# Attention output computed transposed, with DMA placing the result for the layers behind it

## The diff under test

- `intra` and `inter` swap their operands: values [128 x 41] and state [40 x 41] are the stationary side, probabilities and queries the moving side of 128 columns. The output is [1 + 40 rows, heads x tokens], batch 0 on partitions 0 to 40 and batch 1 on 64 to 104; the denominator is row 0.
- ScalarE takes the absolute value of the denominators and copies the output out of PSUM, and one DMA for each batch spreads the denominator row over 40 partitions.
- The output gate is loaded by chunk in the same layout. ScalarE takes exp(-o), GpSimd adds 1, and VectorE computes max(n, 1) * (1 + exp(-o)), its reciprocal over 1024 columns, and the product with the output.
- The result is split in high and low parts in that layout, and 12 DMAs a chunk (16 partitions x 8 heads x 128 tokens, or 8 partitions) put it in `xs`. The rows of the first MLP's weights are reordered on the host to match. `transpose_x0`, `x0_high` and `x0_low` are gone.
- `qk` and `ea` are loaded in two parts without their padding rows. The scratch stores go from SyncE's to ScalarE's queue, the order of the loads at the start is changed, and the output gate is no longer loaded at once. The probabilities are made in two instructions a chunk instead of four.

```diff
             def load_qk(c):
-                sp.dma_start(qk[:, c % 2], qk_d[c]).then_inc(qk_in[c % 2], 16)
+                for b in range(B):
+                    sp.dma_start(qk[64 * b:64 * b + D, c % 2], qk_d[c, b]).then_inc(qk_in[c % 2], 16)
+            def store_x(c, parts):
...
+                        for kc in range(2):
+                            sp.dma_start(xs[:, 3 * part + kc, cols].bitcast(F32),
+                                         src[d0 + 16 * kc:d0 + 16 * (kc + 1)].bitcast(F32)).then_inc(x_in[g], 16)
+                        sp.dma_start(xs[64 * part:64 * (part + 1), 2, cols].bitcast(F32),
+                                     src[d0 + 32:d0 + D].bitcast(F32)).then_inc(x_in[g], 16)
...
             load_qk(0)
-            load_tok(0)
-            sp.wait_ge(acum_done, 1)
-            sp.dma_start(a_scratch[0], a_cum[:, FIRST]).then_inc(a_out[0], 16)
             sp.wait_ge(a_out[0], 16)
             load_a(0)
+            load_tok(0)
             load_qk(1)
-            sp.wait_ge(acum_done, 2)
-            sp.dma_start(a_scratch[1:NCH]...).then_inc(a_out[1], 16)
-            load_tok(1)
             sp.wait_ge(a_out[1], 16)
             load_a(1)
-            sp.dma_start(o_sig[:], o_d).then_inc(o_in, 16)
-            sp.wait_ge(ea_done, 1)
-            sp.dma_start(ea_scratch[1:NCH]...).then_inc(ea_out, 16)
+            sp.wait_ge(ea_out, 16)
+            sp.wait_ge(pads_cleared, 2)
+            load_ea(1)
+            load_tok(1)
+            sp.wait_ge(og_cleared, 1)
+            load_og(0)
             load_raw(0)
+            load_og(1)
             load_raw(1)
-            sp.wait_ge(ea_out, 16)
-            load_ea(1)
             for c in range(2, NCH):
-                sp.wait_ge(prob_done, UNITS * (c - 1))
+                sp.wait_ge(prob_done, 2 * (c - 1))
                 load_a(c)
...
                 load_raw(c)
+                if c > 2:
+                    sp.wait_ge(xlo_done, c - 2)
+                    store_x(c - 3, (0, 1))
+                sp.wait_ge(scale_done, c - 1)
+                load_og(c)
...
+            def take_y(c):                                  # ScalarE
+                for hb in range(2):
...
+                    nc.scalar.activation(nabs[0:65, hs], banks[0:65, Y + hb, :]..., ACT.Abs)
...
+                    nc.scalar.activation(ysb[:, 1 - c % 2, hs], banks[0:YR, Y + hb, :]..., ACT.Identity)
+                act.wait_ge(abs_done, 2 * c + 2)
+                if c > 0:
+                    act.wait_ge(x_done, c)
...
+                for b in range(B):
+                    act.dma_start(nbc[64 * b + 1:64 * b + DV],
+                                  nabs[64 * b:64 * b + 1].unsqueeze(1).to_broadcast([1, D, H, L])).then_inc(nbc_in, 16)
...
-            weights(2)
-            weights(3)
-            weights(4)
...
+            for c in range(NCH):
+                gate_exp(c)
+                take_y(c)
+                if c > 0:
+                    x_high(c - 1)
+                if c < NCH - 2:
+                    weights(c + 2)
...
+            def scale_y(c):                                 # VectorE, in place of finish_chunk
+                dve.wait_ge(nbc_in, 32 * (c + 1))
+                dve.wait_ge(oone_done, c + 1)
+                nc.vector.scalar_tensor_tensor(out=nbc[:], in0=nbc[:], scalar=1.0, in1=og[:, c % 2],
+                                               op0=ALU.max, op1=ALU.mult).then_inc(scale_done, 1)
...
+                nc.vector.reciprocal(nbc[:], nbc[:]).then_inc(recip_done, 1)
...
+                nc.vector.tensor_tensor(ysb[:, 1 - c % 2], ysb[:, 1 - c % 2], nbc[:], ALU.mult).then_inc(x_done, 1)
...
             for c in range(NCH):
                 if c < NCH - 1:
                     probs(c + 1, 0)
...
+                    probs(c + 1, 1)
                     next_state(c)
...
-                finish_chunk(c)
+                if c > 1:
+                    x_low(c - 2)
+                if c > 0:
+                    scale_y(c - 1)
...
+                    if not before and j == 0:               # in the first MLP group
+                        x_low(NCH - 2)
+                        scale_y(NCH - 1)
...
-                        ins = nc.tensor.matmul(banks[:, Y + b, h * DV:(h + 1) * DV], qs[r, c % 2, h], state[r, h],
+                        ins = nc.tensor.matmul(y_of(b, h), state[r, h], qs[r, c % 2, h],
...
-                                               prob[:, c % 2, u, x * L:(x + 1) * L], v_tok(c % 2)[:, n],
+                            ins = nc.tensor.matmul(y_of(b, HU * hb + x), v_tok(c % 2)[:, n],
+                                                   prob[:, c % 2, 2 * hb + b, x * L:(x + 1) * L],
...
                 if G.layer == 0:
-                    pe.wait_ge(xs_ready, KC * (G.g + 1))
+                    pe.wait_ge(x_in[G.g], XDMAS * 16)
```

More of the change, by code:

```diff
@@ L15 @@
 NCH = S // L
-DV = D + 2
+DV = D + 1
 DM = H * D
@@ L32 @@
 HU = H // 2
-QKR = 112
 SR = 64 + D
+YR = 64 + DV
 LOW = 5
+XDMAS = 24
 TOKW = BH * D + BH * DV
@@ L75, in build @@
         banks = ctx.enter_context(nc.psum_tensor("banks", [P, 8, 512], F32))
[L78 to L81, removed]
+        ends = ExitStack()
+        xhi = sb(ends, "x_high", [YR, H, L], F32R)
+        xlo = sb(ends, "x_low", [YR, H, L], F32R)
+        nabs = sb(ends, "n_abs", [SR, H, L])
+        ysb = sb(ends, "y_out", [YR, 2, H, L])
+        nbc = sb(ends, "n_spread", [YR, H, L])
+        og = sb(ends, "o_gates", [YR, 2, H, L])
+        ends.close()
         gate_steps = ExitStack()
@@ L121, in build @@
         ea_in = [sem(f"ea_in{n}") for n in range(2)]
-        o_in = sem("o_in")
+        og_in = [sem(f"og_in{n}") for n in range(2)]
+        nbc_in = sem("nbc_in")
+        x_in = [sem(f"x_in{g}") for g in range(NG)]
         a_out = [sem(f"a_out{n}") for n in range(2)]
@@ L128, in build @@
         cleared = sem("cleared")
+        pads_cleared = sem("pads_cleared")
+        og_cleared = sem("og_cleared")
+        spread_cleared = sem("spread_cleared")
         step = sem("step")
@@ L227, in load_qk, with load_og @@
             def load_qk(c):
-                sp.dma_start(qk[:, c % 2], qk_d[c]).then_inc(qk_in[c % 2], 16)
+                for b in range(B):
+                    sp.dma_start(qk[64 * b:64 * b + D, c % 2], qk_d[c, b]).then_inc(qk_in[c % 2], 16)
+            def load_og(c):
+                for b in range(B):
+                    sp.dma_start(og[64 * b + 1:64 * b + DV, c % 2], og_d[c, b]).then_inc(og_in[c % 2], 16)
+            def store_x(c, parts):
+                g, cc = divmod(c, 2)
+                for b in range(B):
+                    t0 = g * TG + (2 * cc + b) * L
+                    cols = slice(t0, t0 + L)
+                    d0 = 64 * b + 1
+                    for part in parts:
+                        src = xlo if part else xhi
+                        for kc in range(2):
[3 more added lines that the diff above has]
+                                     src[d0 + 32:d0 + D].bitcast(F32)).then_inc(x_in[g], 16)
             def load_tok(c):
@@ L286, in _ @@
                 load_raw(c)
-            for j in range(NCH, NT1 + NT2):
+                if c > 2:
[3 more added lines that the diff above has]
+                load_og(c)
+            for c in range(NCH - 3, NCH):
+                if c == NCH - 1:
+                    load_raw(NCH)
+                    load_raw(NCH + 1)
+                sp.wait_ge(xlo_done, c + 1)
+                store_x(c, (0, 1))
+            for j in range(NCH + 2, NT1 + NT2):
                 load_raw(j)
@@ L349, in _ @@
                 q_scaled(c)
+                gate_plus_one(c - 1)
                 split_tile1(c - 1)
-            pool.wait_ge(x0_ready, 2 * NCH)
+            gate_plus_one(NCH - 1)
+            pool.wait_ge(y_done, 2 * NCH)
             for j in range(LOW, NT1):
                 split_tile1(j)
-            pool.wait_ge(xt_ready, KC * NG)
+            for g in range(NG):
+                pool.wait_ge(x_in[g], XDMAS * 16)
             for j in range(NT2):
@@ L368, in _ @@
             nc.scalar.activation(rows[ROW_WST:ROW_WST + BH, FIRST], a_dec[:, FIRST], ACT.Exp).then_inc(wst_done, 1)
+            act.wait_ge(acum_done, 2)
+            act.dma_start(a_scratch[1:NCH].rearrange("c h t -> h c t"), chunks(a_cum[:, REST])).then_inc(a_out[1], 16)
+            nc.scalar.activation(ea_rows[:, REST], a_cum[:, REST], ACT.Exp).then_inc(ea_done, 1)
+            act.wait_ge(ea_done, 1)
+            act.dma_start(ea_scratch[1:NCH].rearrange("c h t -> h c t"), chunks(ea_rows[:, REST])).then_inc(ea_out, 16)
             def weights(c):
@@ L377, in weights, with gate_exp, x_high @@
                     ins.then_inc(exp_done, 1)
[L379 to L384, removed]
+            def take_y(c):
+                for hb in range(2):
+                    hs = slice(HU * hb, HU * (hb + 1))
+                    act.wait_ge(y_done, 2 * c + hb + 1)
+                    if hb == 0 and c > 0:
+                        act.wait_ge(nbc_in, 32 * c)
```

(39 more changed lines are left out.)

160 lines of the change are left out of this document (62 added, 98 removed).

## The program it belongs to

```python
for t in range(S):                        # B, H, S, D = 2, 8, 768, 40
    m_new = np.maximum(f_gate + m, i_gate)
    f_stab, i_stab = np.exp(f_gate + m - m_new), np.exp(i_gate - m_new)
    C = f_stab * C + i_stab * einsum('bhd,bhe->bhde', vt, kt)
    n = f_stab * n + i_stab * kt
    h_tilde = einsum('bhde,bhe->bhd', C, qt)
    denom = np.maximum(np.abs((n * qt).sum()), 1.0)
    y[:, :, t] = sigmoid(o_gate) * h_tilde / denom
x = y.transpose(0, 2, 1, 3).reshape(1536, 320)
x = ((x @ w_a) * (x @ w_b)) @ w_out       # 320 -> 1536 -> 320
h = x @ w_in                              # 320 -> 2048
out = maximum(0.01 * h, h) @ w_out2       # 2048 -> 320
```

## The kernel as it stood

| what | value |
|---|---|
| time, median of 3 runs | 519.3 us (517.52 to 520.04) |
| the profiled execution's own time / its span | 517.12 us / 515.4 us |
| TensorE busy, span | 469.3 us (91%) |
| VectorE / ScalarE / GpSimd busy | 178.0 / 145.0 / 119.2 us |
| TensorE busy in 0 to 20, 20 to 40, 40 to 60, 60 to 80 us | 5.38, 11.05, 15.50, 10.85 us |
| TensorE busy in 80 to 100, 100 to 120, 120 to 140 us | 19.91, 17.51, 17.37 us |
| DMA share of the same seven stretches | 0.76, 0.95, 0.82, 0.62, 0.54, 0.33, 0.00 |
| the first matmul of the MLPs starts at | 137.69 us |
| ScalarE's exponential of 128x128 (L375), 96 of them | 386 ns each |
| granted TensorE clock | full in every slice |

### Profiler output for the unedited kernel

How to read it: one execution, slowest core, us unless ns; L and a number is a source line. 1 busy time by engine, 2 the same in 40 slices (tenths; PEclk the granted TensorE clock), 3 DMA queues, 4 the chain that set the end, 5 groups by cost and what they waited for, 6 DMA issues and landing times.

```text
span 515.4 us, 6763 instructions
## 1 busy us (share of the span) xinstructions
PE 469.3 (91%) x2750; PEld 424.1 (82%) x2750; DVE 178.0 (35%) x304; ACT 145.0 (28%) x301; POOL 119.2 (23%) x86
## 2 busy tenths in 40 slices
PE   2545938987999999999999999999999999999997
PEld 2535938977988888888888888889899998999986
DVE  8332313262143522422322422353343433333333
ACT  1754340300031212311213212252233332332322
POOL 3245460740199800000000354450000000000000
PEclk9999999999999999999999999999999999999999
DMA  6999570830033400000000122200000100010001
GB/s 203 338 285 284 161 208 22 268 141 0 1 121 125 119 23 1 0 1 0 2 0 1 49 65 61 81 29 1 1 0 1 52 2 1 1 52 0 1 0 52
DMA packets 10895, 35.46 MB, mean 69 GB/s; under 512 B 1168, under 2 KB 2880, under 8 KB 10064
## 3 DMA queue, kind: packets, MB, share of 16 engines
q1 hardware_dynamic: 10864, 35.03, 22.0%
HBM read 32.96 MB, written 2.06 MB: 68 GB/s over the span
## 4 chain that ended last, share of the span: by engine, by line
PE 85%; DMA 7%; DVE 4%; ACT 1%; SPq 1%; issue 0%; DVEq 0%; ACTq 0%
PE banks L735 43%; PE banks L756 28%; PE banks L693 7%; PE banks L681 3%; DMA qk_buf<-qk 2%; DMA ea_scratch<-ea_rows 2%; PE banks L656 1%; DMA weights<-a_scratch 1%; PE banks L705 1%; DMA a_scratch<-a_cum 1%; ACT weights L375 1%; DVE o_scaled L550 1%; PE banks L769 1%; DVE a_dec L483 1%; PE banks L670 0%; DVE x_parts L515 0%
## 5 line engine op out<-in xcount | busy, mean ns | idle before, releaser
L405 ACT ACTIVATE a_copy<-banks 128x512 f32<-128x512 f32 x84 | 50.3, 599 | 286.6 <-PE banks L735 286.6
L735 PE MATMUL banks<-x_parts,w_slots_high 128*128 128x512 f32 x504 | 122.1, 391 | 0.0
L735 PEld LDWEIGHTS banks<-x_parts,w_slots_high 128*128 128x128 f32 x504 | 92.9, 188 | 17.4
L735 PE MATMUL banks<-x_parts,w_slots_low 128*128 128x512 f32 x360 | 88.7, 396 | 0.0
L735 PEld LDWEIGHTS banks<-x_parts,w_slots_low 128*128 128x128 f32 x360 | 67.3, 191 | 13.0
L756 PE MATMUL banks<-w_slots_high,hidden_high 128*128 128x320 f32 x336 | 74.5, 309 | 0.3 <-DVE hidden_low L594 0.3
L583 DVE TENSOR_TENSOR hidden<-banks,a_copy 128x512 f32<-128x512 f32 x36 | 24.9, 692 | 136.4 <-ACT a_copy L405 136.4
L586 DVE SCALAR_TENSOR_TENSOR hidden<-banks,a_copy 128x512 f32<-128x512 f32 x48 | 33.2, 691 | 107.6 <-ACT a_copy L405 107.6
L594 DVE TENSOR_TENSOR hidden_low<-hidden,hidden_high 128x512 fp32r<-128x512 f32 x84 | 62.0, 738 | 0.1
L756 PEld LDWEIGHTS banks<-w_slots_high,hidden_high 128*128 128x128 f32 x336 | 57.8, 188 | 3.7 <-DVE hidden_low L594 0.6
L756 PE MATMUL banks<-w_slots_low,hidden_high 128*128 128x320 f32 x240 | 53.1, 308 | 0.0
(11 more groups left out here) (74 smaller groups left out, 400.0 us busy)
## 6 DMA issues: line engine op xcount, KB each, us to landing
w_raw<-w SPq DMA_DIRECT2D x12, 544.0 KB, 4.6
weights<-a_scratch SPq DMA_DIRECT2D x12, 512.0 KB, 6.9
w_raw<-w SPq DMA_DIRECT2D x16, 352.0 KB, 2.8
qk_buf<-qk SPq DMA_DIRECT2D x6, 896.0 KB, 11.3
tok_buf<-tok SPq DMA_DIRECT2D x6, 656.0 KB, 5.0
ea_cols<-ea_scratch SPq DMA_DIRECT2D x10, 256.0 KB, 9.8
o_sigmoid<-og SPq DMA_DIRECT2D x1, 1920.0 KB, 10.4
out<-x SPq DMA_DIRECT2D x6, 320.0 KB, 2.4
```

Source lines behind the costliest of these rows:

```text
L405: act.activation(acp[:, j % 2], banks[:, 2 * (j % 2), :], ACT.Identity).then_inc(copy_done, 1)
L735: ins = nc.tensor.matmul(out, lhs, rhs, start=(n == 0), stop=(n == len(pairs) - 1))
```

## Timing with the edit

Change in run time: +10.1%.

The changed kernel takes 570.91 us (median of 4 runs, 568.01 to 574.27) against 518.41 us for the kernel before (4 runs, 517.5 to 520.04). The ratio is 1.1011, 95% interval 1.0939 to 1.1084. The profiled execution took 568.01 us, its span is 566.3 us.

What follows compares the result with a forecast made beforehand. VectorE and the transfer queue were to take over from TensorE, and a serial tail to put the first output projection at 154 to 162 us; about 7 us added to 519.3 us gave 526 us, 8 times in 10 between 508 and 541 us.

Steps and rivals of the forecast that it cites:

- TensorE's gain: Attention: 3 to 5 us less in each of six chunks, about 10 us of transposes gone, some 30 us in all.
- the queue of transfers: SyncE: next weights' load stands behind twelve stores of about 0.43 us each, then takes 6.91 us, and 16 exponentials follow.
- the serial finishing of the last chunks: End of attention: scalings of chunks 3, 4 and 5 follow each other; first output projection at 154 to 162 us.
- The intra part: TensorE, each attention chunk: 2 to 4 us estimated in place of 7.00 us.
- The reciprocal over 1024 columns: VectorE's new scaling: 6 to 8 ns a column, so 6.5 to 8.5 us a chunk.
- the length of a chunk: Attention's last two or three chunks: 22 to 24 us each, with late weights behind SyncE's stores.
- the end of the last intra part: End of attention on TensorE: estimated at about 118 us.
- the spread DMA: Between the scalings of chunks 3, 4 and 5: some 4 us each.
- The order of waits in the tail: ScalarE can't copy the first MLP product before the fifth scaling is over; VectorE does the sixth ahead of the second gate.
- The rival that was named: Reciprocal near 1 ns a column: serial tail shrinks by about 20 us, kernel about 502 us; faster by over 0.5%: 0.30.

## Looking back

### Why the prediction missed, though its direction was right

The kernel was forecast slower, at 526 us with a range of 508 to 541 us, and it took 570.9 us. The kinds of cost were named rightly: TensorE's gain is real, and the queue of transfers and the serial finishing of the last chunks eat more than it. But the forecast had the attention end 20 us earlier than before and only the tail behind it lose time. Measured, both lose: the attention ends 16.0 us later, and the tail is 32.4 us longer.

**The main cause of the outcome.** Finishing the transposed output costs what the swap saves and 52 us more, in two places: a serial tail at the end of the attention, and transfers that keep each chunk waiting. Reciprocals and spread DMAs (the transfers that spread the denominator row over 40 partitions) of chunks 3 to 5 stood ahead of the first MLP gate in the order of VectorE and ScalarE, though the first MLP group needs only chunks 0 and 1. With the finishing of chunks 4 and 5 put between that group's tiles, and the spread DMAs and the orders before it kept, the kernel took 537.4 us, 33.5 us less. The rest is the queues: the spread by matmul for the first four chunks, loads ahead of stores in SyncE's queue, and weights ahead of the high part on ScalarE give another 35.5 us, for 501.9 us in all. The chains overlap, so single edits don't add up: leaving out three reciprocals, 19.7 us of the tail, gave 4.7 us once the spread was short, as a chain of stores with 12.0 us a chunk lay right behind.

**What held.** The intra part was put at 2 to 4 us a chunk in place of 7.0 us, and it is 3.6 us. TensorE's busy time was to fall by some 30 us, and it fell by 28.8 us. The reciprocal over 1024 columns was put at 6.5 to 8.5 us from 16 columns at 253 ns, and it is 6.55 us. VectorE was put at about 16 us a chunk, and it is busy 16 to 17 us in the last two; but the chunks last twice as long, so its work does not set their pace. The swap by itself, with everything behind it as before, took 503.2 us; its ratio to the kernel before, 0.967, is a gain of 17 us (12 to 22).

**The step that failed most: the length of a chunk.** The chunks under the new queue were put at 22 to 24 us and the end of the last intra part at 118 us. The last two sets of scores came 33.6 and 32.4 us behind the ones before, and the first MLP matmul starts at 153.7 us. The forecast priced a chain of twelve stores (at 0.43 us each, 5.2 us), the load of the next weights (6.91 us) and 16 exponentials (6.2 us), 18.3 us in all, and rounded it up to 22 to 24 us.

The largest error is what it left out. TensorE's own scores, update and inter part, 8.6 us, stand in the loop, since the low part on VectorE comes behind the state update and the stores behind the low part; from the end of the inter part to the end of the low part there are 1.8 us more, and 2.2 us of issuing the gate and weights loads. The stores take 8.0 us and not 5.2 us: 0.43 us was the issue of a plain load, while one that spreads 16 partitions over 128 takes 0.55 to 0.60 us. The path behind them was wrong, but its price was not: the chain runs through the keys and queries, issued behind the weights, and these land 11.7 us after issue, where the weights and exponentials had been put at 13.1 us. Together that is 32.3 of the measured 32.4 us. With the spread DMA cut to one row, issuing the loads ahead of the stores gave 11.6 us back, which shows that the stores' place in the queue was in the loop.

The Trainium skill, page "DMA: Bandwidth & Descriptors", section "Rules for kernel authors", says that small transfers should be merged and that under 64 KB one pays mostly overhead. As to the issue the trace agrees: a store of 32 KB takes SyncE 0.62 us, one of 64 KB 0.55 to 0.60 us, and a load of 512 KB 0.35 to 0.43 us.

**The second: the spread DMA.** It was put at some 4 us and takes 9.74 and 10.88 us in the tail, where it copies one partition's row forty times; the 256 KB loads that fill 64 partitions from one row of the scratch took 9.8 us in the median in the trace before, and at most 13.7 us. With one row in place of forty the kernel took 549.7 us, 21.3 us less, of which the traces place 14.7 us in the tail. That the tail as a whole was forecast at 36 to 44 us and measured 46.0 us is partly luck: the two spread DMAs cost 12.6 us more than forecast, while the first of the three scalings had begun 5.1 us before the stretch and each took about 9.0 us where 9 to 11 us was forecast. The order of waits in the tail was read rightly: ScalarE copied the first MLP product only behind the fifth scaling (179.92 us), and VectorE did the sixth before the second gate (198.02 us).

**What was not foreseen at all: the spread DMA holds up the other queue.** Without the reciprocal the kernel became slower (582.9 us), because the spread DMA then met the stores, and the issue of two stores took 9.8 us instead of 1.2 us. Moving the stores behind the next loads gave nothing (575.0 us), and stores were held up there too; with the spread cut to one row the same move was worth 11.6 us, with the spread made by matmul 17.7 us. The runs show that the two meet and what it costs. Which resource they share is not shown.

**The rival that was named**, a cheap reciprocal of 1 ns a column and 502 us, did not occur: it costs 6.4 ns a column. But even a free one would not have led there: without it the kernel took 582.9 us, and without it and with the short spread 544.9 us.

The low clock played a small part. TensorE was granted half its clock for much of the attention, where its matmuls take the same time at either level (below). The first output projection took 3.54 us instead of 1.75 us and the projection behind it 4.33 us instead of 3.65 us; that is 2.5 us, all that the stretch from the first output projection to the end lost (2.4 us). A set of 16 first-layer matmuls before it took 6.78 us instead of 3.65 us, while TensorE had to wait for VectorE anyway. The Trainium skill, page "TensorE: Matmul & The Clock Gate", section "Back-to-back issue gap", gives N/1.2 ns as the gap between isolated matmuls of N columns at the low clock, which is 427 ns for 512 columns; 6.78 us for 16 is 424 ns, so the trace agrees there.

What stays open: how much the new order of the loads at the start costs by itself, and whether the spread DMA is slow for its one source partition or for its bytes. The best version, at 501.9 us, is only 5.6 us below the old layout with one exchange in ScalarE's order (507.5 us), so 9.2 of its 14.8 us over the kernel before were to be had without the new layout. Nor was it taken further: its attention still takes 122 us, and VectorE is busy 17.5 of the 20 us from 60 to 80 us.

### What to carry to other kernels

Before a layout is turned to save time on one engine, price what must follow in the new layout as a loop: follow it through every in-order queue, and take each transfer's time from issue to landing behind what stands ahead of it. Work that the next stage doesn't need yet belongs between that stage's tiles, not ahead of its first one: here that was worth 33.5 us. In an in-order engine put what is ready ahead of what waits for a load: a single such exchange made the tuned kernel before 9.2 us faster. And compare a change with the old kernel after the same care: brought to its best, the new layout led the kernel before by 14.8 us, but the kernel before with that one exchange by 5.6 us.

### What the runs showed of the hardware

- A pair of DMAs of 160 KB, each copying one partition's row of 4 KB to 40 partitions, landed after 9.7 to 10.9 us in the tail; with one row of 4 KB each the next pass on VectorE began 3.5 us after their issue. While a pair of the large ones ran, the issue of two stores on another engine's queue took 9.6 to 10.05 us instead of 1.2 us, four times in the kernel without the reciprocal. Whether the single source partition or the bytes make them slow was not separated.
- VectorE's reciprocal costs 6.4 ns a column (6553 ns for 1024, 3.35 us for 512), over five times a plain pass (1.22 us for 1024). Sixteen columns took 253 ns, and the estimate from them came out.
- The fp32 matmuls of the attention, with 42 or 128 moving columns, take the same time at both granted clocks. A stretch of the kernel after, from 40 to 60 us (the columns are the stretch, its length, busy us of PE, PEld, DVE, ACT and POOL with their instructions, the granted clock, the DMA share and GB/s):

```profile
40.00:60.00 20.00, 11.74 (x126) 10.62 (x128) 5.80 (x6) 6.91 (x19) 10.92 (x8) 0.50 0.41 115
```

  The scores there (48.26 us) take 3.79 us a chunk at a clock of 0.50, and 3.79 us in the kernel before at a clock of 1.00 (44.50 us). The old intra part, with its stationary side of 128 columns, takes 7.05 us at either clock (at 86.96 us at 0.50 in the kernel before with ScalarE's order changed, at 96.33 us at 1.00 in the kernel before). Matmuls of 512 columns do double: 16 of the MLP's take 6.78 us instead of 3.65 us, and a fp32 matmul of the spread 2.0 us instead of 1.0 us.
- Turning the operands helped the part with 128 rows of contraction (7.0 us to 3.6 us a chunk), but not the inter part with its 40 rows (3.58 us and 3.59 us), although the load of its stationary side fell from 327 to 185 ns as well.
- The clock also fell in a TensorE that was nearly always busy: in the kernel before with the other ScalarE order it fell near 71 us, where TensorE waited 1.3 us, and stayed at 0.50 from 72 to 98 us, with TensorE busy 25.74 of these 26 us; from 80 to 100 us it was 0.50 at 18.22 us busy of 20, where the profiled execution of the kernel before had 1.00 at 19.91 us. The new order is not the cause by itself: both kernels ran at a mean clock of 1.0 in some executions and of 0.93 or 0.94 in others, and by the times of their runs the low clock cost neither of them anything to speak of.
